# Reordering four places of a fused retention and two-layer feed-forward kernel

## Chip, cores and metric

The kernel runs on one core of one Trainium2 chip. The metric is the device time of one execution in microseconds (us). Before the change it was 672.47 us, the median of 3 runs (671.38 to 673.34).

## What is computed

The reference has three stages, all in float32.

```python
# 1: retention, for 4 batches and 8 heads, 576 positions, head size 64
scores = (q @ k.T) / sqrt(64)
ret = scores * where(i >= j, gamma[h] ** (i - j), 0)
x = (ret @ v)                      # 2304 tokens x 512
# 2: first feed-forward, 512 -> 1024 -> 512
h = x @ w_in
solu = h * softmax(h)
ln = (solu - mean) / sqrt(var + 1e-6) * g_ln
x = ln @ w_out
# 3: second feed-forward, 512 -> 2048 -> 512
h = x @ w_in2
g = where(h >= 1, h, where(h <= -1, 0, (h + 1) ** 2 / 4))
out = g @ w_out2
```

## The kernel before

Every engine has its own hand-written order of instructions, and counting semaphores join them. There is no scheduler. Each engine takes its instructions strictly in the written order, so a wait stops all that stands behind it on that engine. Products of float32 operands are made of three passes of TensorE over a high part ("hi") and the rest ("lo").

**Retention** (`scores`, `updates`, `retention_out`, lines 939 to 1020). The sequence of each batch is cut into five tiles, four of 128 positions and a tail of 64, so there are 20 steps. A step on TensorE is: the scores of this tile (L960), the update of the running state from this tile's keys and values (L974, for the first four tiles of a batch), and then the output of the tile ahead, first from the state (L990) and then from the masked scores (L996). GpSimd multiplies the queries by their decay (L448) and makes the lo parts of w_in between them (`lo_win`, L452). VectorE masks the scores (L748) and multiplies the values by their decay (L736). ScalarE copies the state out of PSUM (`keep_state`, L534) and the output of a step (`keep_x`, L540). `updates` waits for the decayed values of its own tile, and for the copy of the state made by the update ahead of it.

**First feed-forward** (18 tiles of 128 tokens, n = 0 to 17). On TensorE, `h_part` (L1022) makes h of tile n in two halves, and `turn` (L1035) transposes the finished tile n-2. At n = 5, 9, 13 and 17 the transpose of tile n-2 stands between the two halves of h, and `y_part` (L1053) follows, which multiplies a group of four tiles by w_out. For each tile VectorE takes the row maximum (`row_max`, L785), ScalarE the exponential (`exp`, L596), VectorE the product and the mean (`solu_of`, L790 to L797), ScalarE the squares and the variance (`squares`, L602 and L605), and GpSimd the norm (`normed`, L471 and L473). ScalarE then copies the two halves of the transposed tile as hi (`hi_lnT`, L613), and VectorE subtracts them to make lo (`lo_lnT`, L802). At n = 5, 9, 13 and 17 ScalarE's order is `squares(n-1)`, then `hi_lnT(n-2)`, `exp(n)`; VectorE has `lo_lnT(n-2)` ahead of `row_max(n)`. `y_part` waits for that `lo_lnT`.

Between these, all of the weights of the second layer are split in eight pairs. For pair p VectorE makes four sums of raw blocks (`sums_of`, L811 to L820), ScalarE copies three parts as hi (`hi_pair`, L574: outs, three blocks, four blocks of sums), GpSimd subtracts (`split_pair`, L482), and SyncE stores the pair to DRAM and loads the raw blocks of pair p+2 once that store has landed (`load_raw`). Pairs 0, 3 and 6 begin at n = 2, 6 and 10 (`EARLY_PAIR`); on ScalarE their second and third part follow together at n+1.

**Second feed-forward** (three groups of 768 tokens, eight pairs each, i = 0 to 23). The first product is made with seven block products in place of eight. For these, each group needs four sums of token blocks, `mix` (L841, numbers k = 0 to 3), made by VectorE. They are then copied as hi by ScalarE (`hi_toks`, L587) and subtracted by GpSimd (`split_toks`, L490). Group 0 is mixed ahead of the loop; groups 1 and 2 are mixed during pairs 1, 2, 4 and 5 of the group ahead. For pair i TensorE runs `second_in(i)` (seven products, L1109) and then `second_out(i-1)` (L1129). In `second_in`, product 3 waits for ScalarE's first copy of partial sums (`keep`, L663) and product 7 for VectorE's second sum (`add_up(i, 1)`, L880), because the bank is used again. After the products each of four quarters goes through a ramp on ScalarE (L675), a square and a maximum on VectorE (`gate_of`, L890 and L892), a hi copy on ScalarE (`hi_gate`, L686) and a lo subtraction on GpSimd (L514). VectorE also adds the outputs (`add_out`, L901 and L904). ScalarE has `keep(i+1, ...)` behind `hi_gate(i, 3)`.

Of the kernel before, what the change touches and what calls it, by code (L numbers as in the profile page):

```python
# [22 lines left out]
ALU = mybir.AluOpType  # L23
# [7 lines left out]
KM = DM // P  # L31
# [5 lines left out]
NT = len(SEQ_TILES)  # L37
# [5 lines left out]
NX = TOKENS // P  # L43
G1 = 4 * P
N1 = -(-TOKENS // G1)
T1 = G1 // P
# [39 lines left out]
def build(nc, qk, kv, v_tails, w_in, w_out, g_ln, w_in2, w_out2, q_decay, const_tables, ident, w_by_pair, o_by_pair, out):  # L86
    with ExitStack() as ctx:
# [155 lines left out]
        def tok_blocks(g, half):  # L243
# [5 lines left out]
                    (place[:, Z1], raw[:, Z1]), (place[:, Z3], raw[:, Z3]), (place[:, Z2], raw[:, Z2]),  # L249
                    (place[:, Z4], raw[:, Z4]))  # L250

        TOK_AT = (1, 2, 3, 5, 6, 7)
        MIX_AT = (1, 2, 4, 5)

# [4 lines left out]
        def step(b, t):  # L259

            return b * NT + t
# [51 lines left out]
        def ln_part(n, part, a):  # L313

            of = lnT if n // T1 < N1 - 1 else lnT_rest
            return of[:, part, 4 * a:4 * a + 4, n % T1 * P:(n % T1 + 1) * P]

        block = ctx.enter_context(nc.Block())

# [111 lines left out]
        def _(pool):  # L431
# [52 lines left out]
            def split_toks(g, k):  # L484
                hi, (lo, raw) = tok_blocks(g, 0)[k][0], tok_blocks(g, 1)[k]
                pool.wait_ge(tok_hi, 6 * g + k + 1)
                if k >= 2:

                    pool.wait_ge(mixed, 4 * g + (2, 3, 4, 4)[k - 2])
                pool.tensor_tensor(lo, raw, hi.bitcast(F32), ALU.subtract).then_inc(tok_lo, 1)  # L490


            pool.wait_ge(x_ready, NT)
            hi_x(0)
            hi_x(1)
# [14 lines left out]
            for i in range(N2 * NP):  # L510
                for q in range(4):
                    n = 4 * i + q
                    pool.wait_ge(gate_hi, n + 1)
                    pool.tensor_tensor(gs[i % 2][q][:, 1, :], gate[:, n % 2], gs[i % 2][q][:, 0, :].bitcast(F32),  # L514
                                       ALU.subtract).then_inc(gate_lo, 1)
                if i % NP in TOK_AT and i // NP + 1 < N2:
                    split_toks(i // NP + 1, TOK_AT.index(i % NP))


        @block.scalar  # L520
        def _(act):
# [14 lines left out]
            def keep_x(b, t):  # L536
                t0, nq = SEQ_TILES[t]
                i = step(b, t)
                act.wait_ge(out_done, i + 1)
                act.activation(acts[:, :, b * SEQ + t0:b * SEQ + t0 + nq].rearrange("p (c b) q -> p c b q", c=2),  # L540
                               ps_out0[i % 2][:, :, 0:2 * nq].rearrange("p b (c q) -> p c b q", c=2),
                               ACT.Copy).then_inc(x_ready, 1)
# [12 lines left out]
            act.activation(st(0, VAR), minus_half[:], ACT.Copy)  # L555
            for b in range(BATCH):
                for t in range(NT):
                    if t < UPDATES:
                        keep_state(b, t)
                    if (b, t) != (0, 0):  # L560
                        keep_x(*divmod(step(b, t) - 1, NT))
                    if (b, t) in WIN_HI_AT:
                        hi_win(WIN_HI_AT.index((b, t)))
            keep_x(BATCH - 1, NT - 1)
# [56 lines left out]
            for k in range(K1):  # L621
                hi_wout(k)
            for n in range(NX):
                if n >= 2:
                    hi_lnT(n - 2)
                exp(n)
                squares(n)
                for part, behind in enumerate((0, 1, 1)):
                    if n - behind in EARLY_PAIR:
                        hi_pair(EARLY_PAIR[n - behind], part)  # L630
                if n in LATE_PAIRS:
                    for part in range(3):
                        hi_pair(LATE_PAIRS[n][0], part)
                    keep_y(n // T1 - 1, 0)
                    keep_y(n // T1 - 1, 1)
                    for p in LATE_PAIRS[n][1:]:
                        for part in range(3):
                            hi_pair(p, part)
                    keep_y(n // T1 - 1, 2)
                    keep_y(n // T1 - 1, 3)  # L640
# [72 lines left out]
        def _(dve):  # L713
# [106 lines left out]
                    dve.scalar_tensor_tensor(raw[:, S4], raw[:, A12], 1.0, raw[:, S2], ALU.mult,  # L820
                                             ALU.subtract).then_inc(made, 1)

            def mix(g, k):

                j, t0 = g % 2, g * G2
                raw = toks_raw[j][:, 1]
                b11, b12 = acts[:, 0:2, t0:t0 + H2], acts[:, 0:2, t0 + H2:t0 + G2]
                b21, b22 = acts[:, 2:4, t0:t0 + H2], acts[:, 2:4, t0 + H2:t0 + G2]
                if g == 0:

                    dve.wait_ge(y_kept, KM * 2)
                    for one in put_by:
                        dve.wait_ge(one, 32 * (NP // 2))
                else:

                    dve.wait_ge(y_kept, KM * N1)
                    dve.wait_ge(a_done, PIECES * NP * (g - 1) + 1)
                if k in (1, 3):
                    dve.wait_ge(mixed, 4 * g + (1 if k == 1 else 2))
                one, other, to = ((b12, b11, Z1), (b22, raw[:, Z1], Z2), (b22, b12, Z3), (b21, raw[:, Z2], Z4))[k]  # L840
                dve.scalar_tensor_tensor(raw[:, to], one, 1.0, other, ALU.mult, ALU.subtract).then_inc(mixed, 1)  # L841

            for n in range(NX):
                early = n >= T1 and n % T1 == 1
                if early:
                    lo_lnT(n - 2)
                row_max(n)
                if n >= 2 and not early:
                    lo_lnT(n - 2)
                if n == 0:  # L850
                    lo_wout(K1 - 2)
                    lo_wout(K1 - 1)
                solu_of(n)
                if n + 2 < NX:
                    lo_x(n + 2)
                for part in range(2):
                    if n - part in EARLY_PAIR:
                        sums_of(EARLY_PAIR[n - part], part)
                for p in LATE_PAIRS.get(n, ()):
                    sums_of(p, 0)  # L860
                    sums_of(p, 1)
            mix(0, 0)
            mix(0, 1)
            lo_lnT(NX - 2)
            mix(0, 2)
            mix(0, 3)
            lo_lnT(NX - 1)


# [38 lines left out]
            for q in range(3):  # L908
                gate_of(0, q)
            add_up(1, 0)  # L910
            gate_of(0, 3)
            for i in range(1, N2 * NP):
                for k in range(1 if i == 1 else 0, 3):
                    add_up(i, k)
                for q in range(4):
                    gate_of(i, q)
                    add_out(i - 1, q)
                for t in range(4, T2):
                    add_out(i - 1, t)
                if i % NP in MIX_AT and i // NP + 1 < N2:  # L920
                    mix(i // NP + 1, MIX_AT.index(i % NP))
            for t in range(T2):
                add_out(N2 * NP - 1, t)

# [2 lines left out]
        def _(pe):  # L927
# [73 lines left out]
            for b in range(BATCH):  # L1001
                for t in range(NT):
                    scores(b, t)
                    if t < UPDATES:
                        updates(b, t)
                    if (b, t) != (0, 0):
                        retention_out(*divmod(step(b, t) - 1, NT))
            retention_out(BATCH - 1, NT - 1)


# [162 lines left out]
```

## Time and profile before

| what | value |
|---|---|
| median of 3 runs | 672.47 us |
| the profiled execution | 671.85 us |
| its span on the core | 670.0 us |
| TensorE matmul / weight load busy | 97% / 85% |
| VectorE / ScalarE / GpSimd busy | 68% / 40% / 43% |

The times in the rows below are us from the start of the span. The profiled execution is 1.85 us longer than its span, and 0.62 us shorter than the median of the runs. The first feed-forward starts on TensorE at about 70 us and the second one at about 289 us. The granted clock of TensorE was full over the whole span.

### The profile page before, as it was taken

How to read it: one execution, taken by the hardware profiler on the slowest of the kernel's cores; microseconds unless marked ns; L12 is line 12 of the kernel's file. 1: busy time of each engine (PE TensorE's matmuls, PEld its weight loads, DVE VectorE, ACT ScalarE, POOL GpSimd, SP SyncE). 2: the span in 40 equal slices, each digit the busy share in tenths (PEclk: the TensorE clock that was granted, in tenths of full speed). 3: DMA queues.
4: the chain of work that ended last, by engine and by line, in shares of the span. 5: the costliest groups of instructions: out<-in, count | busy, mean ns of one | idle time of the engine just before them, and what ended most of it. 6: DMA issues, size and time to landing. Idle time of an engine off the chain costs nothing.

```text
span 670.0 us, 10659 instructions
## 1 busy us (share of the span) xinstructions
PE 649.5 (97%) x4086; PEld 566.5 (85%) x4086; DVE 455.1 (68%) x689; ACT 269.1 (40%) x502; POOL 287.7 (43%) x221
## 2 busy tenths in 40 slices
PE   7989999999999999999999999999999999999998
PEld 5867887887877888997989988988999999999996
DVE  6777785085185077139977877799789776777776
ACT  2353666265265156234433343343333433333331
POOL 3377156656646225415442444344434442222232
PEclk9999999999999999999999999999999999999999
DMA  9996403674674407042545444654444448555412
GB/s 341 404 408 229 127 0 156 254 272 198 253 260 193 172 1 283 0 148 89 206 167 201 206 195 174 214 226 173 173 174 173 180 186 312 202 211 199 188 64 94
DMA packets 30865, 129.03 MB, mean 193 GB/s; under 512 B 2784, under 2 KB 12000, under 8 KB 22624
## 3 DMA queue, kind: packets, MB, share of 16 engines
q1 hardware_dynamic: 30384, 128.01, 49.4%
q8 instruction: 32, 0.52, 0.3%
q10 hardware_dynamic: 432, 0.36, 0.2%
q14 instruction: 17, 0.14, 0.1%
HBM read 100.57 MB, written 27.79 MB: 192 GB/s over the span
## 4 chain that ended last, share of the span: by engine, by line
PE 77%; DVE 6%; ACT 6%; DMA 5%; issue 2%; POOL 2%; SPq 0%; DVEq 0%; ACTq 0%; POOLq 0%
PE psum L1129 29%; PE psum L1109 24%; PE psum L1053 12%; PE psum L1022 5%; DMA qk<-qk 3%; PE psum L960 2%; DVE solu L794 2%; PE psum L996 2%; ACT junk L602 2%; ACT solu L596 2%; DMA o_by_pair<-outs 2%; ACT lnT L613 2%; PE psum L974 1%; PE psum L990 1%; DMA outs_raw<-w_out 1%
## 5 line engine op out<-in xcount | busy, mean ns | idle before, releaser
L514 POOL TENSOR_TENSOR gs<-gate,gs 128x384 fp32r<-128x384 f32 x96 | 117.7, 1226 | 241.9 <-ACT gs L686 241.9
L1129 PE MATMUL psum<-o_ring,gs 128*128 128x512 f32 x864 | 200.7, 390 | 0.0
L1129 PEld LDWEIGHTS psum<-o_ring,gs 128*128 128x128 f32 x864 | 161.8, 188 | 33.1 <-DVE acc L904 0.3
L1109 PE MATMUL psum<-toks,w_ring 128*128 128x384 f32 x1008 | 180.2, 335 | 4.2 <-DVE sums L880 4.1
L1109 PEld LDWEIGHTS psum<-toks,w_ring 128*128 128x128 f32 x1008 | 175.8, 188 | 7.2 <-DVE sums L880 5.0
L1022 PE MATMUL psum<-win,xs 128*128 128x512 f32 x432 | 103.2, 394 | 0.0
L686 ACT ACTIVATE gs<-gate 128x384 fp32r<-128x384 f32 x96 | 50.4, 525 | 128.8 <-DVE gate L892 128.8
L1022 PEld LDWEIGHTS psum<-win,xs 128*128 128x128 f32 x432 | 79.8, 188 | 16.1
L1053 PE MATMUL psum<-lnT,wout 128*128 128x512 f32 x384 | 88.7, 391 | 3.4 <-DVE lnT L802 3.4
L892 DVE SCALAR_TENSOR_TENSOR gate<-sums,gate 128x384 f32<-128x384 f32 x72 | 88.9, 1234 | 2.5
L1053 PEld LDWEIGHTS psum<-lnT,wout 128*128 128x128 f32 x384 | 71.6, 188 | 19.6 <-issue 4.9
L880 DVE TENSOR_TENSOR sums<-psum,kept 128x384 f32<-128x384 f32 x72 | 39.4, 555 | 69.4 <-PE psum L1109 69.4
L904 DVE TENSOR_TENSOR acc<-psum,acc 128x512 f32<-128x512 f32 x126 | 82.2, 678 | 2.7 <-PE psum L1129 2.7
L890 DVE SCALAR_TENSOR_TENSOR gate<-ramp 128x384 f32<-128x384 f32 x96 | 53.3, 555 | 26.6 <-ACT ramp L675 25.6
L785 DVE TENSOR_REDUCE stats<-psum 128x1 f32<-128x1024 f32 x18 | 22.0, 1221 | 40.2 <-PE psum L1022 40.2
L663 ACT ACTIVATE kept<-psum 128x384 f32<-128x384 f32 x72 | 35.4, 492 | 26.0 <-PE psum L1109 25.8
L675 ACT ACTIVATE ramp<-psum 128x384 f32<-128x384 f32 x24 | 11.8, 492 | 78.6 <-PE psum L1109 78.6
L471 POOL TENSOR_TENSOR rstd<-stats,minus_half 128x1 f32<-128x1 f32 x18 | 10.2, 566 | 65.6 <-ACT stats L605 65.6
L675 ACT ACTIVATE ramp<-sums 128x384 f32<-128x384 f32 x72 | 36.8, 512 | 0.0
L602 ACT ACTIVATE junk<-solu,stats 128x1024 bf16<-128x1024 f32 x18 | 20.7, 1151 | 34.8 <-DVE stats L797 34.8
L482 POOL TENSOR_TENSOR pieces<-pieces_raw,pieces 128x768 fp32r<-128x768 f32 (+1 forms) x16 | 33.8, 2126 | 0.0
L448 POOL TENSOR_TENSOR qk<-qk,qdec 128x512 f32<-128x512 f32 x15 | 20.9, 1394 | 19.8 <-DMA qk<-qk 17.3
(77 smaller groups left out, 608.5 us busy)
## 6 DMA issues: line engine op xcount, KB each, us to landing
w_ring<-w_by_pair SPq DMA_DIRECT2D x24, 1792.0 KB, 8.8
o_ring<-o_by_pair SPq DMA_DIRECT2D x24, 1024.0 KB, 4.8
w_by_pair<-pieces SPq DMA_DIRECT2D x8, 1792.0 KB, 7.4
kv<-kv SPq DMA_DIRECT2D x16, 512.0 KB, 13.8
o_by_pair<-outs SPq DMA_DIRECT2D x8, 1024.0 KB, 9.4
qk<-qk SPq DMA_DIRECT2D x15, 512.0 KB, 13.7
out<-acc SPq DMA_DIRECT2D x18, 256.0 KB, 6.8
outs_raw<-w_out SPq DMA_DIRECT2D x8, 512.0 KB, 5.7
```

Of the source, the lines that this page charges most:

```text
L514: pool.tensor_tensor(gs[i % 2][q][:, 1, :], gate[:, n % 2], gs[i % 2][q][:, 0, :].bitcast(F32), ALU.subtract).then_inc(gate_lo, 1)
L663: act.activation(kept[k][:], source[:, 0:H2], ACT.Copy).then_inc(was_kept, 1)
L675: act.activation(ramp[:, n % 2], source, ACT.Relu, bias=0.5, scale=0.5).then_inc(ramp_done, 1)
L686: act.activation(gs[i % 2][q][:, 0, :], gate[:, n % 2], ACT.Copy).then_inc(gate_hi, 1)
L880: dve.tensor_tensor(sums[:, k, :], bank[:, 0:H2], kept[other][:], ALU.add).then_inc(summed, 1)
L890: dve.scalar_tensor_tensor(to, r, 1.0, r, ALU.min, ALU.mult).then_inc(sq2_done, 1)
L892: dve.scalar_tensor_tensor(to, value, 1.0, to, ALU.mult, ALU.max).then_inc(gate_done, 1)
L904: dve.tensor_tensor(acc[:, t, :], ps_o[m % 4], acc[:, t, :], ALU.add).then_inc(added, 1)
L1022: last = pe.matmul(ps_h[j][:, a * BANK:(a + 1) * BANK], xs[:, j, x, k, :], win[:, w, k, a * BANK:(a + 1) * BANK], start=(k == 0 and (x, w) ...
L1053: last = pe.matmul(ps_y[m % 2][:, 0:wide], wout[:, w, k, m * P:(m + 1) * P], of[:, x, k, 0:wide], start=(k == 0 and (w, x) == (0, 0)), sto ...
L1109: last = pe.matmul(bank, w_ring[j][:, w, a, k, :], toks[g % 2][:, t, b, k, :], start=(first and k == 0 and (w, t) == (0, 0)), stop=(last_o ...
L1129: last = pe.matmul(ps_o[m % 4], gs[j][q][:, x, cols], o_ring[j][:, w, c, :], start=(c == 0 and (x, w) == (0, 0)), stop=(c == 1 and x == 1))
```

## The change

Four things are moved.

1. In retention, `updates` of a step stands behind `retention_out` of the tile ahead on TensorE, and `keep_state` behind `keep_x` on ScalarE.
2. In the first feed-forward, for n = 4, 8, 12 and 16 (`ahead(n)`), ScalarE has `hi_lnT(n-1)` between `exp(n)` and `squares(n)`, and VectorE has `lo_lnT(n-1)` behind `solu_of(n)`. The third part of the hi copies of pairs 0, 3 and 6 goes to the tile after, behind `squares`. TensorE's order stays.
3. The four token sums of groups 1 and 2 are made by GpSimd (`next_mix`), behind the lo subtractions of the same pair, and no longer by VectorE. Group 0's stay on VectorE.
4. `add_up(1, 1)` on VectorE goes ahead of `gate_of(0, 3)`.

```diff
+        def mix_of(g, k):
+            raw, t0 = toks_raw[g % 2][:, 1], g * G2
...
+            return ((raw[:, Z1], b12, b11), (raw[:, Z2], b22, raw[:, Z1]), (raw[:, Z3], b22, b12),
+                    (raw[:, Z4], b21, raw[:, Z2]))[k]
...
+        def ahead(n):
+            return n >= T1 and n % T1 == 0 and n + 1 < NX
...
+            def next_mix(g, k):
+                pool.wait_ge(y_kept, KM * N1)
+                pool.wait_ge(a_done, PIECES * NP * (g - 1) + 1)
+                if k in (1, 3):
+                    pool.wait_ge(mixed, 4 * g + (1 if k == 1 else 2))
+                to, one, other = mix_of(g, k)
+                pool.tensor_tensor(to, one, other, ALU.subtract).then_inc(mixed, 1)
...
                 if i % NP in TOK_AT and i // NP + 1 < N2:
                     split_toks(i // NP + 1, TOK_AT.index(i % NP))
+                if i % NP in MIX_AT and i // NP + 1 < N2:
+                    next_mix(i // NP + 1, MIX_AT.index(i % NP))
...
+                    if (b, t) != (0, 0):
+                        keep_x(*divmod(step(b, t) - 1, NT))
                     if t < UPDATES:
                         keep_state(b, t)
-                    if (b, t) != (0, 0):
-                        keep_x(*divmod(step(b, t) - 1, NT))
...
-                if n >= 2:
+                if n >= 2 and not ahead(n - 1):
                     hi_lnT(n - 2)
                 exp(n)
+                if ahead(n):
+                    hi_lnT(n - 1)
                 squares(n)
-                for part, behind in enumerate((0, 1, 1)):
-                    if n - behind in EARLY_PAIR:
-                        hi_pair(EARLY_PAIR[n - behind], part)
+                for part in range(3):
+                    if n - part in EARLY_PAIR:
+                        hi_pair(EARLY_PAIR[n - part], part)
...
-                early = n >= T1 and n % T1 == 1
-                if early:
-                    lo_lnT(n - 2)
                 row_max(n)
-                if n >= 2 and not early:
+                if n >= 2 and not ahead(n - 1):
                     lo_lnT(n - 2)
...
                 solu_of(n)
+                if ahead(n):
+                    lo_lnT(n - 1)
...
             add_up(1, 0)
+            add_up(1, 1)
             gate_of(0, 3)
             for i in range(1, N2 * NP):
-                for k in range(1 if i == 1 else 0, 3):
+                for k in range(2 if i == 1 else 0, 3):
                     add_up(i, k)
...
-                if i % NP in MIX_AT and i // NP + 1 < N2:
-                    mix(i // NP + 1, MIX_AT.index(i % NP))
...
                     scores(b, t)
+                    if (b, t) != (0, 0):
+                        retention_out(*divmod(step(b, t) - 1, NT))
                     if t < UPDATES:
                         updates(b, t)
-                    if (b, t) != (0, 0):
-                        retention_out(*divmod(step(b, t) - 1, NT))
```

## Rows read from the trace of the kernel before

**Rows 1.** The page: busy time of each engine, its share of the span, instructions.
```profile
PE 649.5 (97%) x4086; PEld 566.5 (85%) x4086; DVE 455.1 (68%) x689; ACT 269.1 (40%) x502; POOL 287.7 (43%) x221
```
**Rows 2.** Waits of TensorE: us in total, times, longest; "issue" shows no releaser.
```profile
PE psum L1109 <- DVE sums L880: 4.1, 3, 1.6
PE psum L1053 <- DVE lnT L802: 3.4, 4, 1.1
PE psum L974 <- issue: 2.5, 3, 1.5
...
PE psum L1035 <- DVE lnT L802: 1.5, 1, 1.5
...
PEld psum L1035 <- issue: 2.3, 3, 1.9
```
**Rows 3.** Timeline, retention: start, duration, engine, line, [idle time before and its releaser].
```profile
42.16 2.35 POOL L452 TENSOR_TENSOR win<-win_raw,win 128x1024 fp32r<-128x1024 f32 x1
42.38 2.68 DVE L736 TENSOR_TENSOR kv<-kv,tables 128x512 f32<-128x512 f32 x1
...
53.64 2.96 POOL L448 TENSOR_TENSOR qk<-qk,qdec 128x512 f32<-128x512 f32 x2
...
56.20 1.16 PE L960 MATMUL psum<-qk 64*128 64x128 f32 x16
```
**Rows 4.** Timeline, tiles 3 to 5 of the first feed-forward, up to the first y_part.
```profile
98.81 1.78 ACT L574 ACTIVATE pieces<-pieces_raw 128x768 fp32r<-128x768 f32 x2
...
101.45 1.12 ACT L596 ACTIVATE solu<-psum,stats 128x1024 f32<-128x1024 f32 x1
...
102.56 1.05 PE L1035 MATMUL psum<-idn,solu 128*128 128x128 f32 x8
...
103.08 1.28 DVE L794 SCALAR_TENSOR_TENSOR solu<-psum,stats,solu 128x1024 f32<-128x1024 f32 x1
...
105.97 1.07 ACT L613 ACTIVATE lnT<-psum 128x512 fp32r<-128x512 f32 x2
...
106.59 1.29 DVE L802 TENSOR_TENSOR lnT<-psum,lnT 128x512 fp32r<-128x512 f32 x2 [1.43 <-ACT lnT L613]
...
107.42 4.80 PE L1053 MATMUL psum<-lnT,wout 128*128 128x512 f32 x20 [1.06 <-DVE lnT L802]
```
**Rows 5.** Timeline, tiles 10 to 13: the sums of pair 6, and the transpose of tile 11.
```profile
190.01 0.43 DVE L811 SCALAR_TENSOR_TENSOR pieces_raw<-raw,pieces_raw 128x256 f32<-128x256 f32 x1 [1.47 <-DMA outs_raw<-w_out]
...
201.22 1.06 PE L1035 MATMUL psum<-idn,solu 128*128 128x128 f32 x8 [1.46 <-DVE lnT L802]
```
**Rows 6.** Timeline, pairs 0 to 2 (i) of the second feed-forward.
```profile
302.94 1.23 DVE L892 SCALAR_TENSOR_TENSOR gate<-sums,gate 128x384 f32<-128x384 f32 x1
...
304.69 1.33 PE L1109 MATMUL psum<-toks,w_ring 128*128 128x384 f32 x6 [1.65 <-DVE sums L880]
...
306.06 0.49 ACT L675 ACTIVATE ramp<-psum 128x384 f32<-128x384 f32 x1 [0.59 <-PE psum L1109]
...
315.32 0.49 ACT L663 ACTIVATE kept<-psum 128x384 f32<-128x384 f32 x1
```
**Rows 7.** Timeline, pair 3 (i): the second token sum of group 1 and TensorE's wait.
```profile
331.90 3.52 POOL L490 TENSOR_TENSOR toks<-acts,toks 128x1536 fp32r<-128x1536 f32 x1
...
332.01 4.22 DVE L841 SCALAR_TENSOR_TENSOR toks_raw<-acts,toks_raw 128x768 f32<-128x768 f32 x1
...
337.22 1.31 PE L1109 MATMUL psum<-toks,w_ring 128*128 128x384 f32 x6 [1.22 <-DVE sums L880]
```
**Rows 8.** By line: count, duration in ns (least/median/most), first and last start.
```profile
L802 DVE TENSOR_TENSOR lnT<-psum,lnT x32: 673/681/693, 87.6 to 253.5; 128x512 fp32r<-128x512 f32 x32
L736 DVE TENSOR_TENSOR kv<-kv,tables x16: 673/792/2886, 7.3 to 62.5; 128x512 f32<-128x512 f32 x16
L490 POOL TENSOR_TENSOR toks<-toks_raw,toks x12: 1827/1851/2577, 268.1 to 536.5; 128x768 fp32r<-128x768 f32 x12
L841 DVE SCALAR_TENSOR_TENSOR toks_raw<-acts x6: 941/1436/2562, 258.4 to 490.1; 128x768 f32<-128x768 f32 x6
```

More of the change, by code:

```diff
@@ L250, in tok_blocks @@
                     (place[:, Z4], raw[:, Z4]))
+        def mix_of(g, k):
+            raw, t0 = toks_raw[g % 2][:, 1], g * G2
+            b11, b12 = acts[:, 0:2, t0:t0 + H2], acts[:, 0:2, t0 + H2:t0 + G2]
+            b21, b22 = acts[:, 2:4, t0:t0 + H2], acts[:, 2:4, t0 + H2:t0 + G2]
+            return ((raw[:, Z1], b12, b11), (raw[:, Z2], b22, raw[:, Z1]), (raw[:, Z3], b22, b12),
+                    (raw[:, Z4], b21, raw[:, Z2]))[k]
         TOK_AT = (1, 2, 3, 5, 6, 7)
@@ L821, in sums_of, with first_mix @@
                                              ALU.subtract).then_inc(made, 1)
[L823 to L837, printed above, removed]
+            def first_mix(k):
+                dve.wait_ge(y_kept, KM * 2)
+                for one in put_by:
+                    dve.wait_ge(one, 32 * (NP // 2))
                 if k in (1, 3):
-                    dve.wait_ge(mixed, 4 * g + (1 if k == 1 else 2))
-                one, other, to = ((b12, b11, Z1), (b22, raw[:, Z1], Z2), (b22, b12, Z3), (b21, raw[:, Z2], Z4))[k]
-                dve.scalar_tensor_tensor(raw[:, to], one, 1.0, other, ALU.mult, ALU.subtract).then_inc(mixed, 1)
+                    dve.wait_ge(mixed, 1 if k == 1 else 2)
+                to, one, other = mix_of(0, k)
+                dve.scalar_tensor_tensor(to, one, 1.0, other, ALU.mult, ALU.subtract).then_inc(mixed, 1)
             for n in range(NX):
-                early = n >= T1 and n % T1 == 1
-                if early:
-                    lo_lnT(n - 2)
                 row_max(n)
-                if n >= 2 and not early:
+                if n >= 2 and not ahead(n - 1):
                     lo_lnT(n - 2)
@@ L861, in _ @@
                     sums_of(p, 1)
-            mix(0, 0)
-            mix(0, 1)
+            first_mix(0)
+            first_mix(1)
             lo_lnT(NX - 2)
-            mix(0, 2)
-            mix(0, 3)
+            first_mix(2)
+            first_mix(3)
             lo_lnT(NX - 1)
```

## The prediction

> **What bounds the kernel now.** I read the busy shares first: TensorE is busy for 97% of the span, no other engine above 68% [rows 1]. So a change that leaves TensorE's work alone, as this one does, can only win TensorE's idle time. The waits of TensorE by releaser [rows 2] say how much that is and behind what it stands. Three waits of 4.1 us in all are product 7 of `second_in` waiting for a VectorE sum. Four waits of 3.4 us are `y_part` waiting for the lo half of a transposed tile, and one of 1.5 us is the transpose of tile 11 waiting for that of tile 10. Three waits of 2.5 us stand before a state update, with no releaser in the records. Two small ones, 0.2 us each, are left on the weight side of the transpose when the 1.9 us of tile 11 are taken from the 2.3. That is about 12 us of prize, against 671.85 us of the profiled execution. The timelines then show each wait.
>
> **Part 1, the state update.** In the row of VectorE's value product one takes 2.68 us while GpSimd runs a lo part of w_in that began 0.2 us ahead of it [rows 3], where its least is 673 ns [rows 8]. The update on TensorE needs these values, so it waits, longest 1.5 us [rows 2]. Behind the output the update has that output's matmuls ahead of it, and the wait is covered. Another of the three, 0.6 us, lies next to it; the third, 0.4 us, lies in the first 36 us, where the queries' DMA sets the pace, and gives nothing. So 2.1 us are freed at about 50 us. Late next is GpSimd's query product: two of them take from 53.64 to 56.60, one is then ready at about 55.12, and TensorE began the scores that need it at 56.20 [rows 3]. So no more than 1.1 us gets past that place. I take 0.9. Bounds: 0 (the queries take all) and 2.5. On ScalarE `keep_state` now stands behind a copy of an output; both follow TensorE's new order, and the state has a whole step until it is read. No DMA is moved; SyncE's loads wait for outputs, which come earlier, if anything.
>
> **Part 2, the tile halves.** The row of `y_part` says 1.06 us idle, released by the lo half [rows 4]. Going back: the lo subtraction (1.29) waited 1.43 us for the hi copy, and that copy began at 105.97 behind the squares of tile 4, though the transpose was finished at about 103.6. In the new order ScalarE copies ahead of the squares. The third hi part of pair 0 has also left tile 3: the two parts took 1.78 us for 3 and 4 blocks [rows 4], so the third is 1.02 us, and the copy of tile 2, the exponential (1.12) and the product on VectorE (103.08) all come some 0.8 us earlier, and the transpose its 0.2 us. The hi copy then runs from about 102.95 to 104.05 on ScalarE. VectorE finishes product and mean at about 103.7 and the lo halves 1.29 us later, at 105.0. The second half of h ends at 107.42 - 1.06 - 0.2 = 106.15. So the cover is 1.1 us and both waits vanish: 1.27 us. The same rows repeat at tile 9: 1.27. Tile 17 has what is left of the 3.4: 0.2. Tile 13 has 1.06 too, and the transpose wait of 1.46 [rows 5]: ScalarE held the hi copy of tile 10 behind both hi parts of pair 6. Taking 1.02 us from ahead of it gives at most that; VectorE is not free at once behind its row maximum, and I take 0.84. So 1.9 for tile 13. Sum 1.27 + 1.27 + 1.9 + 0.2 = 4.6 us.
>
> What pays: the squares start about 0.3 us behind where they could, and the norm of that tile with them, but its transpose stands behind the 22 us of `y_part`. The moved third part lies behind the squares, where ScalarE waited for the row maximum of the next tile; GpSimd subtracts it a tile later in either order. The store of pairs 0 and 3 then goes out 0.6 us earlier than before while TensorE is 1.3 us earlier, so it loses 0.7 us against TensorE; SyncE has `load_raw` behind that store, and VectorE sits idle in `y_part` at that time. Bounds: 2.5 (tile 13 gives nothing, the others 0.8 each) and 5.2 (tile 13 gives all of 2.5).
>
> **Part 3, the sums on GpSimd.** In pair 3 the VectorE sum takes 4.22 us, most of it beside GpSimd's 3.52 us, and product 7 waits 1.22 us [rows 7]. Group 2 has the same rows at 457 to 463 us, so two of the three waits on sums are of this kind: 2.4 us. The other mixes, of pairs 2, 5 and 6 by `second_in`, hold up nothing. With the sum off VectorE, `add_up` follows product by product and the wait is gone. GpSimd pays: its subtraction of that shape is 1.85 us (least 1.83, most 2.58), on VectorE it was 0.94 at the least [rows 8]. So eight times 1.85 = 14.8 us come onto an engine that is 43% busy. In the tightest pair, the one above, GpSimd is done at 331.90 + 3.52 + 1.85 = 337.3, and the first lo subtraction of the next gates comes at about 340.9, or 339.7 with TensorE 1.2 us earlier. Cover 2.4 us; without it each us over would delay gates. The hi copy of the third sum may wait 0.5 us at pair 5, with 3 us to spare ahead of the ramp.
>
> The Trainium skill (GPSIMD Engine Reference, the section on elementwise work side by side) says that two-input elementwise work belongs on the Vector engine, about 2x slower on GpSimd. The rows agree: 1.85 against 0.94. By that rule alone the move would lose 0.9 us eight times, 7 us, if GpSimd were on the path.
>
> Whether VectorE is held by the new GpSimd work depends on what it runs then: sums whose one input is PSUM. The row for `lo_lnT`, of that kind, has 673 to 693 ns over 32, GpSimd busy or not; the value product with both inputs in SBUF ranges to 2886 [rows 8]. So I count 0.
>
> The Trainium skill (SBUF — State Buffer, the section on who interferes with whom) calls the pair of ports that the two engines share an exclusive lock, held for a whole instruction. By that the gate's first square, both inputs in SBUF, would be held for the rest of a GpSimd sum if it came before that ended; that is the second rival.
>
> **Part 4, the second sum of pair 1.** Product 7 waits 1.65 us for it [rows 6]. Ahead of the gate it runs at about 302.4 in place of 304.1, and TensorE resumes 1.65 us earlier. The gate loses little: its maximum started at 302.94 and took 1.23 us, being held by GpSimd, so 0.5 us of shift vanishes in that hold. But the gain doesn't all last. The ramp of pair 1 waited 0.59 us for TensorE [rows 6]; this is all that the gate chain can move up, since hi copies stand ahead of it. The chain (four gates, then the first copy of pair 2 at 315.32 + 0.49) thus ends at about 315.3, and product 3 of pair 2, which needs that copy and began at about 316.15, can start at 315.35: gain 0.8. TensorE shows a new wait of 0.85 us there. Bounds: 0 and 1.65.
>
> **Sum.** 0.9 + 4.6 + 2.4 + 0.8 = 8.7 us from 671.85, 663.15 for a profiled execution. The median of runs was 0.62 us above that execution, so I predict 672.47 - 8.7 = 663.8.
>
> **Rivals.**
> A, the load takes it back (0.15). At tile 10 VectorE waited 1.47 us for raw weights of pair 6 [rows 5]. This load stands behind a store, and if DMAs don't move up with TensorE the wait grows by up to the 2.5 us gained at tiles 5 and 9, and the tile 13 gain of 1.9 turns into a new transpose wait. Against it: the store is released by GpSimd's work on tile 9, which moves up as well. Gain 8.7 - 2.5 = 6.2, so 666.3.
> B, GpSimd's sums hold the gates (0.10). A sum of 2.58 us [rows 8] instead of 1.85 in the tightest pairs ends beside the gate's first square. The chain slack to the next product 3 is 0.3 us, so 0.4 us is lost in each of four pairs with a sum, 1.6 in all: 665.4.
> C, part 1 gives nothing, since queries or values set the pace (0.08): 664.7.
> D, slower (0.05). Place: ScalarE's state copy behind the output's copy. Between two updates the bank is held until the copy is made. If that copy came after the next scores and output, each of 16 updates would wait about 0.8 us (a copy and its signals), 12.8 us against 7.8 us of other gains: 677.5. It decides from the point at which the copy lags by more than a scores and an output, some 2.7 us. Against it: ScalarE is 40% busy [rows 1] and idle ahead of these copies.
> The rest, 0.62, is the forecast.
>
> **Range and chances.** The forecast's own bounds: the best of all parts is 2.5 + 5.2 + 2.4 + 1.65 = 11.8, the worst that I believe together 6. The range 661.2 to 667.0 holds these, A, B and C, and leaves out D and the ends. About 0.3% (2 us) is what a measurement of this kernel can tell from no change. Faster 0.92, within 0.3% 0.04, slower 0.04.
>
> **What would show it.** Right: no wait before `y_part`; the state update waits on nothing; product 7 waits on no sum; a wait of some 0.85 us on L663 at pair 2; a GpSimd sum of 1.8 to 2.0 us. Wrong: the transpose of tile 11 still waits over 1.4 us on L802 (A), L890 long in pairs 3 and 11 (B), the L974 group waiting on state copies (D).

## The result and the profile after

The changed kernel takes 663.29 us (median of 6 runs, 662.11 to 666.37) against 672.09 us for the kernel before on the same chip. The ratio is 0.9872, 95% interval 0.9848 to 0.9896. The forecast was 663.8 us, in a range of 661.2 to 667.0. The sum came out, but its four terms missed in both directions and cancelled. The profiled execution took 663.59 us with a span of 661.7.

The page's busy line answers to [rows 1]. The shares moved as the change says: VectorE gave 18 us away and GpSimd took 14.

```profile
PE 648.7 (98%) x4086; PEld 567.6 (86%) x4086; DVE 436.9 (66%) x681; ACT 268.4 (41%) x502; POOL 302.0 (46%) x229
```

The waits of TensorE in the changed kernel answer to [rows 2]. L1122 are the products of `second_in`, L1035 those of `h_part`, L1048 the transposes, L973 the scores.

```profile
PE psum L973 <- POOL qk L460: 3.0, 4, 1.2
PE psum L1035 <- DVE xs L785: 1.5, 2, 1.1
...
PE psum L1122 <- ACT kept L688: 1.1, 2, 0.9
PE psum L1048 <- DVE lnT L827: 1.0, 2, 0.5
```

Nearly every wait that the prediction aimed at is gone: no line for `y_part`, none for a product waiting on a VectorE sum, none for the state update on an unnamed releaser. Only the transpose of tile 11 still waits, 0.52 us in place of 1.46. The queries from GpSimd, which the prediction named as late next, and the first copy of pair 2, also named, have grown. In the kernel before these two lines read:

```profile
PE psum L960 <- POOL qk L448: 2.0, 2, 1.1
...
PE psum L1109 <- ACT kept L663: 0.2, 1, 0.2
```

New are `h_part` waiting for `lo_x`, and the transpose of tile 7 waiting for the halves of tile 6. The prediction had a new wait for late raw weights only as its rival A, and expected its sign at another place: a transpose of tile 11 that waits over 1.4 us.

To see what each place gave, I cut the span at marks that every kernel has: the start on TensorE of the first `h_part`, of the four `y_part` groups, of `second_in(0)`, and of `second_out(0)`, `(1)` and `(2)`. The table has the time between marks in us, from one profile of each kernel; a hundredth more or less is rounding. The names in it are those of the experiments below.

| kernel | to h | to y 1 | to y 2 | to y 3 | to y 4 | to in 0 | to out 0 | to out 1 | to out 2 |
|---|---|---|---|---|---|---|---|---|---|
| before | 69.8 | 37.65 | 48.49 | 50.19 | 47.59 | 35.19 | 16.98 | 15.50 | 17.01 |
| changed | 67.7 | 36.38 | 48.58 | 49.19 | 47.16 | 35.07 | 15.25 | 16.72 | 15.51 |
| e1_update | 67.3 | 37.65 | 48.48 | 48.89 | 47.60 | 35.17 | 16.97 | 15.50 | 17.03 |
| e2_halves | 71.7 | 36.39 | 48.23 | 48.55 | 47.16 | 35.07 | 17.00 | 15.50 | 17.01 |
| e3_sums | 70.6 | 37.67 | 48.49 | 48.92 | 47.59 | 35.19 | 16.98 | 15.50 | 15.51 |
| e4_second | 70.3 | 37.66 | 48.50 | 50.31 | 47.58 | 35.20 | 15.22 | 16.82 | 17.02 |
| e5_split | 68.1 | 36.41 | 47.14 | 47.16 | 47.14 | 35.10 | 15.24 | 16.73 | 15.51 |
| e6_later | 69.1 | 36.41 | 47.97 | 47.95 | 47.15 | 35.09 | 15.24 | 16.74 | 15.50 |
| e8_both | 67.8 | 36.46 | 47.95 | 47.97 | 47.17 | 35.10 | 15.23 | 16.74 | 15.51 |
| e9_keep | 67.9 | 36.39 | 47.15 | 47.16 | 47.13 | 35.10 | 15.22 | 15.51 | 15.51 |
| e10_halved | 71.4 | 37.71 | 48.47 | 50.07 | 47.63 | 35.21 | 16.95 | 15.51 | 17.03 |
| e11_undo1 | 70.2 | 36.43 | 49.55 | 48.85 | 47.17 | 35.10 | 15.23 | 16.73 | 15.50 |

Against before, the changed kernel wins 2.0 us by the first mark (part 1), 1.27 - 0.09 + 1.00 + 0.43 + 0.12 = 2.7 us over the next five (part 2), 1.73 - 1.22 = 0.5 us in the two after (part 4), and 1.5 us in the last and once more in group 2 (part 3, 3.0 us). That is 8.2 of the 8.3 us by which the span is shorter. The parts were put at 0.9, 4.6, 0.8 and 2.4.

Part 2 worked as told at the first `y_part`. The timeline of tile 4 in the changed kernel, which answers to [rows 4]:

```profile
96.77 0.83 ACT L597 ACTIVATE pieces<-pieces_raw 128x768 fp32r<-128x768 f32 x1
...
101.15 1.09 ACT L636 ACTIVATE lnT<-psum 128x512 fp32r<-128x512 f32 x2 [1.45 <-PE psum L1048]
...
101.78 1.29 DVE L827 TENSOR_TENSOR lnT<-psum,lnT 128x512 fp32r<-128x512 f32 x2 [0.18 <-ACT lnT L636]
...
104.12 21.92 PE L1066 MATMUL psum<-lnT,wout 128*128 128x512 f32 x96
```

One hi part stands where there were two. The hi copy waits for TensorE's transpose in place of the squares, and the lo half ends at 103.1, 1.0 us ahead of `y_part`, which carries no wait. The cover was put at 1.1.

### The profile page after: what moved, and what is told of

It reads as the page before. It is cut to its first block, busy times and chain, and to the rows that moved or that the text cites. A ratio compares the mean times of both kernels' runs of the same rounds, so it can differ in the third digit from the quotient of the medians.

```text
span 661.7 us, 10659 instructions
## 1 busy us (share of the span) xinstructions
PE 648.7 (98%) x4086; PEld 567.6 (86%) x4086; DVE 436.9 (66%) x681; ACT 268.4 (41%) x502; POOL 302.0 (46%) x229
## 3 DMA queue, kind: packets, MB, share of 16 engines
q1 hardware_dynamic: 30384, 128.01, 50.3%
## 4 chain that ended last, share of the span: by engine, by line
PE 74%; DMA 10%; SPq 5%; POOL 4%; DVE 3%; ACT 3%; issue 1%; ACTq 0%; DVEq 0%
PE psum L1142 29%; PE psum L1122 25%; PE psum L1066 8%; PE psum L1035 8%; DMA o_by_pair<-outs 6%; DMA qk<-qk 2%; DMA outs_raw<-w_out 2%; PE psum L1048 1%; SPq L337 1%; POOL win L464 1%; SPq L341 1%; POOL qk L460 1%; DVE gate L904 1%; ACT junk L625 1%; ACT lnT L636 1%
## 5 line engine op out<-in xcount | busy, mean ns | idle before, releaser
L1122 PE MATMUL psum<-toks,w_ring 128*128 128x384 f32 x1008 | 179.8, 335 | 1.1 <-ACT kept L688 1.1
L1122 PEld LDWEIGHTS psum<-toks,w_ring 128*128 128x128 f32 x1008 | 175.8, 188 | 3.7 <-ACT kept L688 1.7
L1035 PE MATMUL psum<-win,xs 128*128 128x512 f32 x432 | 103.2, 394 | 1.5 <-DVE xs L785 1.5
L1035 PEld LDWEIGHTS psum<-win,xs 128*128 128x128 f32 x432 | 79.8, 188 | 18.0 <-DVE xs L785 2.0
```

Of the source, the lines that this page charges most:

```text
L1035: last = pe.matmul(ps_h[j][:, a * BANK:(a + 1) * BANK], xs[:, j, x, k, :], win[:, w, k, a * BANK:(a + 1) * BANK], start=(k == 0 and (x, w) ...
L1122: last = pe.matmul(bank, w_ring[j][:, w, a, k, :], toks[g % 2][:, t, b, k, :], start=(first and k == 0 and (w, t) == (0, 0)), stop=(last_o ...
```

## The experiments

**Each part alone, on the kernel before.** These four ran on one chip, beside 16 runs of the kernel before (672.81 us).

e1_update has the two hunks of part 1 and nothing else: ScalarE's (`keep_state` behind `keep_x`) and TensorE's, shown here.

```diff
+                    if (b, t) != (0, 0):
+                        retention_out(*divmod(step(b, t) - 1, NT))
                     if t < UPDATES:
                         updates(b, t)
-                    if (b, t) != (0, 0):
-                        retention_out(*divmod(step(b, t) - 1, NT))
```

> The kernel before with part 1 alone (state update behind the output). The prediction's sum gave 0.9 us, since GpSimd's query product would be late next. In the changed kernel the first feed-forward starts 2.0 us earlier (69.8 to 67.7). Theory A (the sum was short because TensorE's step itself got shorter, 3.32 to 3.18 us, and the stall of 1.0 us inside the scores at 59.7 was tied to the order): 2.0 us again at the start of the first feed-forward, steps of 3.18 us, no stall at 59 us, and the whole kernel about 2 us faster. Rival (chance: the stall inside the scores is not tied to the order and the queries' landing differs from run to run): 0.5 to 1.1 us, with the stall somewhere in these steps.

Measured: 669.79 us (668.06 to 671.24, 6 runs), ratio 0.9957 (0.994 to 0.9973), so about 2.9 us. The first feed-forward starts at 67.3. Theory A of the expectation holds, with more than it said.

e2_halves has the hunks of part 2: `ahead`, `hi_lnT` and `lo_lnT` at their new places, and the third hi part a tile later.

```diff
                 exp(n)
+                if ahead(n):
+                    hi_lnT(n - 1)
                 squares(n)
```

> The kernel before with part 2 alone (tile halves ahead of the squares). By the prediction each stage up to a y_part gets 1.27, 1.27, 1.9 and 0.2 us shorter, 4.6 in all. Theory A (the raw weights of pairs 3 and 6 land too late once TensorE is earlier, and VectorE and ScalarE wait for them in order): the first stage 1.27 us shorter, the second 0 to 0.3, the third about 1.0, the last 0.2 to 0.5, in all 2.5 to 3.1; VectorE waits about 3 us on DMA ahead of the first sums of pairs 3 and 6, where before it was 0 and 1.5. Rival: the loss in the changed kernel came from part 1 shifting the DMAs against TensorE; then this kernel shows the full 4.6.

Measured: 669.93 us (668.18 to 670.43, 4 runs), ratio 0.9952 (0.9933 to 0.9971). By the table it is 1.26, 0.26, 1.64 and 0.43 us shorter to the four `y_part` marks, 3.6 in all, against one profile of before. The second mark tells the theories apart: 0.26, not 1.27. VectorE waits 2.62 and 3.02 us for the raw blocks ahead of the first sums of pairs 3 and 6. So the loss at tile 9 is there without part 1. The third mark is less sharp than I wrote: in the five profiles of the old tile order (before, e1, e3, e4, e10) it reads 50.2, 48.9, 48.9, 50.3 and 50.1 us, since the 1.5 us wait of [rows 5] is there in some executions and nearly absent in others.

e3_sums has the hunks of part 3: `next_mix` on GpSimd, no `mix` in VectorE's loop.

> The kernel before with part 3 alone (GpSimd makes the token sums of groups 1 and 2). The prediction's term is 2.4 us; the changed kernel's TensorE landmarks show 1.5 us at each of two places. Theory A (a stopped product also pays its restart, so each place gives 1.5): 3.0 us. Rival B (GpSimd's sums hold VectorE's gates): 0.8 to 2.4 us and gate rows above 1.25 us in pairs 3 and 11. Both: no wait of L1109-products on a sum but that of pair 1.

Measured: 669.58 us (668.37 to 671.01, 5 runs), ratio 0.9958 (0.9943 to 0.9973), so 2.8 us. The stage to `second_out(2)` is 1.50 us shorter though the row of the wait said 1.22 [rows 7]. No square of a gate beside a new sum took longer than usual. Theory A.

e4_second has the hunk of part 4.

```diff
             add_up(1, 0)
+            add_up(1, 1)
             gate_of(0, 3)
```

> The kernel before with part 4 alone (second sum of pair 1 ahead of a gate). The prediction's term is 0.8 us with a new wait of 0.85 us on the first copy of pair 2. Theory A (the gate chain of pair 1 sets the end): second_out(0) starts 1.65 to 1.75 us earlier, second_out(1) only 0.5 to 0.8 us, and the kernel is within 0.3% of before. Rival (the wait is of another making, such as the weights of the ring): the wait is not on L663's copies and the gain is nearer 1.65.

Measured: 672.50 us (10 runs), ratio 0.9998 (0.9982 to 1.0013). The 1.76 us won at `second_out(0)` are followed by 1.32 us lost at `second_out(1)`. Theory A: 0.44 us left, which no run of the whole kernel can tell from nothing. The timeline of the changed kernel shows where it goes; it answers to [rows 6]:

```profile
295.91 3.62 PE L1122 MATMUL psum<-toks,w_ring 128*128 128x384 f32 x18 [0.15 <-ACT kept L688]
...
309.82 0.52 ACT L711 ACTIVATE gs<-gate 128x384 fp32r<-128x384 f32 x1 [1.84 <-DVE gate L906]
...
310.25 0.85 ACT L688 ACTIVATE kept<-psum 128x384 f32<-128x384 f32 x2
...
310.78 5.47 PE L1122 MATMUL psum<-toks,w_ring 128*128 128x384 f32 x30 [0.94 <-ACT kept L688]
```

Eighteen products run through where twelve and a stop stood. Then product 3 of pair 2 waits 0.94 us for a copy on ScalarE, and ScalarE was idle 1.84 us ahead of the gate that stands before that copy. That idle time led to e9.

**What holds tiles 7 and 11.** The timeline of the changed kernel from the load of pair 3's raw blocks to `y_part` 2:

```profile
131.74 0.38 SPq L387 DMA_DIRECT2D pieces_raw<-w_in  x1
...
139.68 1.07 ACT L597 ACTIVATE outs<-outs_raw 128x1024 fp32r<-128x1024 f32 x1 [2.12 <-DMA outs_raw<-w_out]
139.68 0.42 DVE L836 SCALAR_TENSOR_TENSOR pieces_raw<-raw,pieces_raw 128x256 f32<-128x256 f32 x1 [3.04 <-DMA outs_raw<-w_out]
...
145.50 3.04 PE L1035 MATMUL psum<-win,xs 128*128 128x512 f32 x12 [0.43 <-DVE xs L785]
...
149.04 1.06 PE L1048 MATMUL psum<-idn,solu 128*128 128x128 f32 x8 [0.51 <-DVE lnT L827]
```

VectorE has the sums of pair 3 ahead of the row maximum of tile 7, and stands 3.04 us until the raw blocks land. Behind it the row maximum, the halves, the product and `lo_x(9)` are late, and TensorE waits twice for them. At tile 11 the same wait is 3.66 us, where it was 1.47 [rows 5]. Three kernels asked whether this is the cause.

e5_split gives the store and the load of a pair two semaphores each. The blocks of w_in2 are then loaded when the store of `pieces` has landed, not that of `outs` too, and VectorE waits for them alone. ScalarE's hi copies also wait only for the blocks that they read.

```diff
-                    sp.wait_ge(put_by[j], 32 * (p // 2))
+                    sp.wait_ge(put_by[j], 16 * (p // 2))
...
+                if p >= 2:
+                    sp.wait_ge(put_o[j], 16 * (p // 2))
                 sp.dma_start(outs_raw[j][:, 1], ...
-                    "(c p) n -> p c n", c=2)).then_inc(raw_in[j], 16)
+                    "(c p) n -> p c n", c=2)).then_inc(outs_in[j], 16)
...
-                    dve.wait_ge(raw_in[j], 64 * (p // 2 + 1))
+                    dve.wait_ge(raw_in[j], 48 * (p // 2 + 1))
```

> The changed kernel with the store and the load of a pair's raw blocks joined by two semaphores each in place of one: the blocks of w_in2 are loaded once the larger store has landed, and VectorE waits for these blocks alone, not for w_out2's. Theory A (the raw weights' landing is what holds tiles 7 and 11): VectorE's waits on DMA ahead of the sums of pairs 3 and 6 fall from 3.0 and 3.7 us to 1 to 2, the stages up to the second and third y_part get 0.5 to 1.5 us shorter together. Rival (the stages are long because hi copies and sums stand on ScalarE and VectorE whatever the load does): no stage shorter by over 0.2 us. ScalarE still waits for the blocks of w_out2 ahead of a tile's halves, which may keep all of it.

Measured: 660.46 us (660.09 to 661.11, 4 runs), ratio to before 0.9825 (0.9806 to 0.9844). Two rows of its timeline, load and first sum of pair 3:

```profile
126.28 0.38 SPq L389 DMA_DIRECT2D pieces_raw<-w_in  x1
...
136.94 0.42 DVE L844 SCALAR_TENSOR_TENSOR pieces_raw<-raw,pieces_raw 128x256 f32<-128x256 f32 x1
```

The load is issued 5.5 us earlier, and the sum carries no wait. The edit does two things at once, and no run has them apart: besides the earlier load, VectorE no longer waits for w_out2. In the changed kernel the last block of w_in2 had landed at 137.3 us and that of w_out2 at 139.7, so the shared semaphore held 2.3 of the 3.04 us. Both stages fall to 47.14 and 47.16 us, the length of the stage to y 4, which has no such load: 1.44 and 2.03 us less than in the changed kernel, where 0.5 to 1.5 together was expected. The cause is shown, and the cure was larger than I gave it, as the whole wait went and not a part.

e6_later keeps the load late and moves what waits for it: first sums behind `lo_x` of tiles 7 and 11, first hi copy between `exp` and `squares`, first subtraction ahead of the norm.

```diff
                 for part in range(2):
-                    if n - part in EARLY_PAIR:
+                    if n - part in EARLY_PAIR and (part or n == 2):
+                        if part and n > 3:
+                            sums_of(EARLY_PAIR[n - 1], 0)
                         sums_of(EARLY_PAIR[n - part], part)
```

> The changed kernel with the first sums, the first hi copy and the first subtraction of pairs 3 and 6 moved to the tile after (7 and 11): sums behind lo_x, hi copy between exp and squares, subtraction ahead of the norm. Nothing waits for the raw weights then. Theory A (late raw weights): TensorE's waits on lo_x and on the halves in tiles 9 and 13 vanish, the second stage gets 1.2 us shorter and the third about 1.0, the kernel 1.5 to 2.3 us faster than the changed one (about 661). Rival (the work itself is too much for VectorE and ScalarE in those tiles): the waits move to the tile after, gain under 0.5 us or a loss.

Measured: 662.17 us (661.47 to 663.11, 4 runs), ratio 0.985 (0.983 to 0.987); stages 47.97 and 47.95. So 0.61 and 1.24 us of the two come back, and 0.8 us each stays, with a transpose wait on the halves of the tile ahead. The medians show 1.1 us, less than the 1.5 expected. Both answers of the expectation hold in part: the waits for the load are gone, and more work in one tile leaves a smaller wait behind.

> The two edits together (later sums and hi copies of pairs 3 and 6, and the split semaphores). Theory A: as the later sums alone within 0.3 us, since no wait for raw weights is left to shorten. Rival (stores also gate later loads in y_part): up to 1 us more.

e8_both joins the two edits. Measured: 661.93 us (661.77 to 662.67, 5 runs), stages 47.95 and 47.97 as in e6. Once the load is early, moving its users is only a loss of 0.8 us a stage. That is what the move costs by itself.

**GpSimd's cover.** e7_thrice makes each of the eight token sums three times.

```diff
+                for turn in range(2):
+                    pool.tensor_tensor(to, one, other, ALU.subtract).then_inc(again, 1)
+                    pool.wait_ge(again, 2 * (4 * (g - 1) + k) + turn + 1)
                 pool.tensor_tensor(to, one, other, ALU.subtract).then_inc(mixed, 1)
```

> The changed kernel with each token sum on GpSimd made three times (two repeats to the same place), so 3.7 us more in each of eight pairs. The prediction put GpSimd's cover in the tightest pair at 2.4 us. Theory A (cover as said): in pairs 3 and 11 the first lo subtraction of the gates comes 1 to 1.5 us late, the gate chain with it, and TensorE waits about 1 us at the first copy of the pair after; in the other six pairs nothing; in all 2 to 3 us slower than the changed kernel. Rival (GpSimd off the path whatever it does): no change. Rival (any GpSimd sum holds VectorE): over 6 us slower.

Measured, one execution: 670.95 us, a span of 669.1, and 365.7 us from `second_in(0)` to the last `second_out` against 357.7 in the changed kernel: 8.0 us, not 2 to 3. Its rows at pair 3, VectorE's first gate square and product 3 of the next pair:

```profile
331.85 2.22 DVE L908 SCALAR_TENSOR_TENSOR gate<-ramp 128x384 f32<-128x384 f32 x1 [1.01 <-ACT ramp L704]
...
343.19 4.11 PE L1126 MATMUL psum<-toks,w_ring 128*128 128x384 f32 x22 [1.28 <-ACT kept L692]
```

and one row of its waits:

```profile
ACT toks L614 <- POOL toks_raw L516: 8.6, 2, 4.3
```

The square takes 2.22 us in place of 0.56 while GpSimd's sums run: the hold of rival B is real, it only has no room in the changed kernel. And there are two ways on that I had not counted. The hi copy of the third sum stood 4.3 us on ScalarE, ahead of the ramp, twice; the changed kernel has 0.45 us there, twice, against a forecast of 0.5. Pairs with a smaller subtraction beside the sum also ran over. By stages, 5.2 us of the 8.0 lie in the three with a square of over 2.2 us, and 2.2 us in the two with the late hi copy. The size is that of the expectation's last rival, by which any GpSimd sum holds VectorE. Its mechanism doesn't hold for single sums: in the changed kernel no square beside one of the eight is long. There the sum of pair 3 ends at 331.93 us and the first lo subtraction of the next gates starts at 334.10, a cover of 2.2 us against 2.4 foretold. So the cover was said right for single sums, and what lies past it was said too small.

**Retention.** e10_halved is the kernel before with each lo part of w_in made in two halves.

```diff
-                pool.tensor_tensor(win[:, 1, k, :], win_raw[:, k, :], win[:, 0, k, :].bitcast(F32),
+                pool.tensor_tensor(win[:, 1, k, 0:half], win_raw[:, k, 0:half], win[:, 0, k, 0:half].bitcast(F32),
...
+                pool.tensor_tensor(win[:, 1, k, half:FF1], win_raw[:, k, half:FF1],
```

> The kernel before with each lo part of w_in on GpSimd made in two halves. Theory A (VectorE's value product is held for the whole of the GpSimd instruction that runs beside it): VectorE's longest value product falls from 2.9 us to about 1.9 or less, TensorE's waits of 1.5 and 0.6 us at the state update fall below 0.9 in sum, and the first feed-forward starts 0.5 to 1.3 us earlier than the 69.8 to 70.6 us of the old order. Rival (the two engines share, and only the sum of the work counts): the value product stays as long and the waits stay.

Measured, one execution: the value product by line, to set against 673/792/2886 ns [rows 8]:

```profile
L739 DVE TENSOR_TENSOR kv<-kv,tables x16: 674/684/1781, 9.2 to 63.8; 128x512 f32<-128x512 f32 x16
```

Its longest is 1.8 us. That alone isn't proof, as it is 2.0 us in e5 and e9, which have the whole instructions. The ends of the rows say more. In [rows 3] the value product ends 0.55 us behind the GpSimd instruction that it ran beside (45.06 against 44.51 us). Beside a half it does so too:

```profile
47.22 1.26 POOL L453 TENSOR_TENSOR win<-win_raw,win 128x512 fp32r<-128x512 f32 x1
47.78 1.25 DVE L739 TENSOR_TENSOR kv<-kv,tables 128x512 f32<-128x512 f32 x1
```

GpSimd ends at 48.48 us and the value product at 49.03. Alone it takes 0.67 us, so it did most of its work once the other had finished, whatever that one's length. That is Theory A: the value product is held for the GpSimd instruction beside it. The Trainium skill (SBUF — State Buffer, the section on who interferes with whom) has it as an exclusive lock for a whole instruction, and the halved kernel agrees. The unnamed waits at the state update are 0.5 us here and 2.5 in before, but e2 has 0.3 with the whole instructions, so that fall shows nothing. And the third part failed: the first feed-forward starts at 71.4 us, no earlier. This execution has other stalls in retention in their place, 0.9 and 0.6 us with no releaser. One execution doesn't tell whether these belong to the edit; e2, whose retention is that of before, has such stalls as well and starts at 71.7.

> The changed kernel with part 1 undone (state update and state copy ahead of the output again). Theory A (part 1 gives 2.0 to 2.6 us, of it 0.8 us the hidden waits, about 0.14 us for each of the steps behind the queries' wait and 1.0 us a stall inside the scores that shows in the old order alone): the first feed-forward starts at 69.8 to 71 us, with steps of 3.32 us and the stall of 1.0 us in the scores at about 60 us. Rival (0.9 us as predicted, the rest being chance): it starts at 68.6 us or sooner.

e11_undo1 is the changed kernel with the two hunks of part 1 turned back. It starts at 70.2 us, 2.5 us behind the changed kernel. The starts of the scores in the last steps, the changed kernel first, then e11:

```profile
55.72 1.16 PE L973 MATMUL psum<-qk 64*128 64x128 f32 x16 [0.40 <-POOL qk L460]
...
58.30 1.16 PE L973 MATMUL psum<-qk 64*128 64x128 f32 x16
...
61.48 1.16 PE L973 MATMUL psum<-qk 64*128 64x128 f32 x16
```

```profile
56.64 1.16 PE L973 MATMUL psum<-qk 64*128 64x128 f32 x16
...
59.22 0.93 PE L973 MATMUL psum<-qk 64*128 64x128 f32 x11
...
61.14 0.50 PE L973 MATMUL psum<-qk 64*128 64x128 f32 x5 [0.99 <-issue]
...
63.80 1.16 PE L973 MATMUL psum<-qk 64*128 64x128 f32 x16
```

A full step takes 3.18 us in the new order. In the old one it takes 3.32 us (12.48 to 15.80 in before), and here 4.58 with a stall of 0.99 us inside one set of scores. Theory A holds in its start, its steps and its stall. The old order starts the feed-forward at 69.8, 70.6, 70.3, 71.7, 71.4 and 70.2 us in six profiles, the new one at 67.7, 67.3, 68.1, 69.1, 67.9, 67.8 and 67.9 in seven. The means are 70.7 and 68.0.

The traces narrow down what the stalls are. The 13 profiles together have 39 waits of TensorE in retention, after the first 5 us, that are 0.24 us or longer and have no releaser. Twelve stand before a state update. The other 27 stand at only five places in TensorE's stream of records, numbers 706, 1218, 1474, 1729 and 1985, which are multiples of 256 apart to within one. And each ends 2.4 to 2.6 us behind the start of a packet of 16 KB on the queue that the page lists as `q8 instruction`, with 32 such packets for TensorE's 8369 records. So these stalls are most likely TensorE waiting for its next block of instructions. No run changed that loading, so it isn't shown. In the four kernels with the stall of 0.99 us the packet started when TensorE was 33 records short of number 1985, and in the other nine 78 to 115 short; why it starts late is open. Summed over retention these stalls are 1.0 to 3.4 us in the old order (mean 2.0) and 0.3 to 2.2 in the new (mean 0.9). That is 1.1 of the 2.7 us between the two means.

**A faster kernel.** e9_keep is e5_split with the first copy of pair 2 ahead of the last hi gate of pair 1 on ScalarE.

```diff
-                    for k in range(3):
+                    for k in range(1 if i == 2 else 0, 3):
                         keep(i, k)
...
+                if i == 1:
+                    keep(2, 0)
                 hi_gate(i, 3)
```

> The kernel with the split semaphores, and in addition ScalarE's first copy of pair 2 ahead of the last hi gate of pair 1. Theory A (the new wait of 0.94 us at pair 2 is ScalarE's order: the copy's source is ready a us before and ScalarE idles ahead of that gate): the wait vanishes, second_out(1) starts 1.2 us earlier against second_in(0), and the kernel is 1.2 us faster than with the split alone (660.5 to 659.3). Rival (the gate chain itself holds pair 2, by its banks or sums): the wait moves to product 7 or to the start of pair 2, gain under 0.4 us.

Measured: 659.01 us (658.34 to 659.33, 5 runs), ratio to before 0.9793 (0.9776 to 0.9809). It was timed on another chip than e5; against each other the two medians stand 1.5 us apart, expected were 1.2. The stage to `second_out(1)` is 15.51 us instead of 16.73, and the row of the copy now waits on TensorE:

```profile
304.29 7.47 PE L1132 MATMUL psum<-toks,w_ring 128*128 128x384 f32 x42
305.55 0.49 ACT L696 ACTIVATE kept<-psum 128x384 f32<-128x384 f32 x1 [0.83 <-PE psum L1132]
```

It beats both kernels, and its TensorE has no wait above 0.2 us from the first `h_part` to the end.

## Why the prediction was right, and where not

**Part 1, put at 0.9 us, gave 2.0 in the profile and about 2.7 over all of them.** The mechanism was right up to the queries: the waits at the state update are hidden, and GpSimd's query product is late next, with 0.40 us in the row at 55.72, the place that was named. Up to there the sum holds: 56.20 to 55.72 is 0.48 us, with the first query behind the DMA 0.33 us later than in before, 0.81 in all. The bound at that place was read a little too wide. The row of [rows 3] joins two products, and I halved it; the first one took 1.72 us and was ready at 55.36, so 0.84 us could get past:

```profile
53.64 1.72 POOL L448 TENSOR_TENSOR qk<-qk,qdec 128x512 f32<-128x512 f32 x1
```

What failed is the bound "no more than 1.1 us gets past that place". It assumed that all behind that place stays as long as it was. From there to the first feed-forward it took 13.57 us before and 12.02 after. The step with the stall inside its scores took 4.58 us against 3.32, so 1.26 us for 0.99 us idle, and two full steps are 0.14 us shorter each. I had seen neither, and the stall stood in the trace with its own row. The upper bound of 2.5 held only by chance, as it was the sum of other waits. The stall is there in before, e3, e4 and e11 at the same set of scores. In the new order one kernel of seven, e6, has 0.28 us at that place and the others none. What points to its cause stands in the section on retention; how the order comes to move it stays open.

**Part 2, put at 4.6 us, gave 2.7.** The term of the first stage was exact: 1.27 us. At the second stage the step "the same rows repeat at tile 9" failed. The rows did repeat, but what stands behind them did not: the load of pair 3 landed just as VectorE came to it in before, so VectorE showed no wait there (it landed at 139.88 us, and the sum began at 139.97), and I took its absence for cover. TensorE 3.3 us earlier then found it 3.0 us late. This is rival A, which I gave 0.15 and placed at tile 10 alone, with a loss of at most 2.5 us. By e5's stages it took 1.44 us at tile 9 and 2.03 at tile 13, 3.5 in all. The size of the prize was off too, the other way: without the load there were 1.34 us to win at tile 9, 3.0 at tile 13 (1.3 of them in some executions of the old order only) and 0.4 at tile 17.

The argument against rival A, that the store moves up as well, was wrong in its chain. The store of pair 1 went from 122.14 to 119.10 us, 3.0 us earlier, but took 12.6 us to land where it had taken 10.6, running beside pair 2's loads, and the next load was then issued at 131.74 against 132.71, only 1.0 us earlier.

**Part 3, put at 2.4 us, gave 3.0.** The mechanism held in each point: GpSimd's sums take 1.85 us, they hold no gate, the hi copy waits 0.45 us. The size was off because I took the matmul's idle time, 1.22 us, for the cost of the stop. The stage gave 1.50; the weight loads' idle in the same place was 1.54 us.

**Part 4, put at 0.8 us, gave 0.5.** The gain at product 7 was put at 1.65 us and came at 1.73. The new wait was foretold at 0.85 us on L663's copy and came at 0.94. Again its cost on the stage is larger than the wait in the row, 1.22 us, and this is what made the term too large.

The rival that GpSimd's sums hold the gates had its mechanism borne out by e7, and its case did not occur in the changed kernel. The slower rival, state copies behind the output's, never showed: no state update waits for a copy in any profile.

So two terms were too small (1.1 and 0.6 us) and two too large (1.9 and 0.3), and the total is within 0.5 us of the forecast. That closeness is luck.

## What to carry to other kernels

When a change makes the bounding engine earlier, list the DMAs that engines in its service wait for in order, also those with no wait in the old trace, and ask how much earlier each must land and whether its whole chain moves: here the store, its neighbours on the queues, the load. A wait on two transfers under one semaphore is only as early as the later one; giving each its own semaphore won 2.8 us, where moving the work around it (e6) won 1.1. And read a stop's cost from the stage. In four places here it lay between the idle time in the matmul row and that in the weight loads' row: 1.27 us between 1.06 and 1.46 at the first `y_part`, 1.50 between 1.22 and 1.54, 1.73 between 1.65 and 1.97, and 1.22 between 0.94 and 1.26.

## What the hardware showed unexpectedly

- A stop of TensorE ahead of product 7 cost 1.50 us of stage for 1.22 us of matmul idle, twice, and one of 0.94 cost 1.22.
- A state update behind an output in place of behind the scores makes a full step of TensorE 0.14 us shorter (3.32 to 3.18), with the same matmuls. No run tells why.
- With the same order of retention its end lies anywhere between 69.8 and 71.7 us in six profiles, largely with the stalls at blocks of 256 records: 1.0 us of them in before, the earliest, and 3.4 in e2, the latest. The third stage of the first feed-forward takes 48.9 or 50.2 us. A term of a sum read from one such execution carries that much doubt by itself.
